# One program block for MLP and experts: the first expert's weights loaded and split, and the routing constants made, during the last MLP

**Trace summary.** How to read it: one execution, slowest core, us unless ns; L and a number is a source line. 1 busy time by engine, 2 the same in 40 slices (tenths; PEclk the granted TensorE clock), 3 DMA queues, 4 the chain that set the end, 5 groups by cost and what they waited for, 6 DMA issues and landing times. The chain is left out here.

```text
span 1143.0 us, 19941 instructions
## 1 busy us (share of the span) xinstructions
PE 1060.0 (93%) x7054; PEld 922.7 (81%) x7055; DVE 521.7 (46%) x1008; ACT 471.1 (41%) x894; POOL 349.9 (31%) x332
## 2 busy tenths in 40 slices
PE   6998999999789999979999998999759999999995
PEld 5765889999579999957999986999647887787784
DVE  4665544544354454434444542222385533245631
ACT  5775534444454444355444433111233533334630
POOL 4455122543303354330434431452120111111121
PEclk9999999999999999999999998999859999999998
DMA  7886051624335262442415212120256443155511
GB/s 160 192 184 179 19 135 48 162 72 122 123 70 115 68 162 73 124 128 63 114 49 141 74 38 79 47 87 15 96 188 247 144 148 115 58 180 180 180 38 34
DMA packets 110649, 127.26 MB, mean 111 GB/s; under 512 B 67213, under 2 KB 67213, under 8 KB 110544
## 3 DMA queue, kind: packets, MB, share of 16 engines
q1 hardware_dynamic: 104480, 114.54, 35.3%
q0 software_dynamic: 3520, 10.75, 2.9%
q10 hardware_dynamic: 2544, 0.59, 0.2%
HBM read 87.90 MB, written 10.22 MB: 86 GB/s over the span
## 5 line engine op out<-in xcount | busy, mean ns | idle before, releaser
L783 ACT ACTIVATE ex<-score_banks,stat 128x576 f32<-128x576 f32 x132 | 97.9, 741 | 183.0 <-DVE stat L920 183.0
L473 POOL CAST w_hi<-stage 128x1024 fp32r<-128x1024 f32 x64 | 66.6, 1041 | 305.8 <-PE mlp_banks L682 260.4
L682 PE MATMUL mlp_banks<-u_hi,w_hi 128*128 128x320 f32 (+1 forms) x512 | 157.0, 307 | 3.1 <-ACT u_hi L833 2.3
L690 PE MATMUL mlp_banks<-hid_hi,w_hi 128*128 128x320 f32 (+1 forms) x512 | 158.1, 309 | 0.8 <-DVE hid_lo L969 0.8
L929 DVE SCALAR_TENSOR_TENSOR ex<-score_banks,stat,ex 128x576 f32<-128x576 f32 x132 | 107.7, 816 | 108.7 <-ACT stat L787 107.1
L478 POOL TENSOR_TENSOR w_lo<-stage,w_hi 128x1024 fp32r<-128x1024 f32 (+1 forms) x70 | 154.1, 2204 | 4.8
L682 PE MATMUL mlp_banks<-u_hi,w_lo 128*128 128x320 f32 (+1 forms) x512 | 151.4, 296 | 0.0
L690 PE MATMUL mlp_banks<-hid_hi,w_lo 128*128 128x320 f32 (+1 forms) x512 | 151.3, 296 | 0.0
L682 PE MATMUL mlp_banks<-u_lo,w_hi 128*128 128x320 f32 (+1 forms) x512 | 151.3, 296 | 0.0
L690 PE MATMUL mlp_banks<-hid_lo,w_hi 128*128 128x320 f32 (+1 forms) x512 | 151.3, 295 | 0.0
L920 DVE TENSOR_REDUCE stat<-score_banks 128x1 f32<-128x576 f32 x132 | 99.4, 753 | 35.8 <-PE score_banks L615 26.9
(11 more groups left out here) (233 smaller groups left out, 1975.0 us busy)
## 6 DMA issues: line engine op xcount, KB each, us to landing
stage<-in_moe_w_ch SPq DMA_DIRECT2D x64, 512.0 KB, 3.6
w_raw<-in_moe_w SPq DMA_DIRECT2D x64, 512.0 KB, 5.5
q_tiles<-q_parts SPq DMA_DIRECT2D x30, 320.0 KB, 4.4
q_tiles<-q_parts SPq DMA_DIRECT2D x60, 160.0 KB, 4.3
k_tiles<-k_parts SPq DMA_DIRECT2D x60, 144.0 KB, 3.5
raw_q<-in_q SPq DMA_DIRECT2D x32, 128.0 KB, 3.2
raw_v<-in_v SPq DMA_DIRECT2D x32, 128.0 KB, 2.7
raw_k<-in_k SPq DMA_DIRECT2D x28, 128.0 KB, 2.7
```

Of the source, the lines that this page charges most:

```text
L473: nc.gpsimd.tensor_copy(w_hi[:, n % RING], stage[:, n % 2]).then_inc(w_upper, 1)
L682: last = nc.tensor.matmul(bank[:, 0:w], ch1(a, g, d, c), of[:, d, cols], start=(d == 0 and n == 0), stop=(d == KC - 1 and n == 2))
L690: last = nc.tensor.matmul(bank[:, 0:w], ch2(a, g, q, c), of[:, q, 0:w], start=(q == 0 and n == 0), stop=(q == QUARTER - 1 and n == 2))
L783: nc.scalar.activation(ex_of(n), score_of(n), ACT.Exp, bias=stat[:, n % 4, 0:1], scale=-1.0).then_inc(exp_done, 1)
```

**Old kernel.**

| what | value |
|---|---|
| measured time, median of 3 | 1145.09 us |
| profiled execution: its own time / span | 1144.81 us / 1143.0 us |
| mean granted TensorE clock | 0.973 |
| PE busy over the span | 1060.0 us (93%) |
| DVE / ACT / POOL busy | 521.7 / 471.1 / 349.9 us |
| PE busy in 800 to 810 / 820 to 830 / 870 to 880 us | 10.00 / 1.27 / 10.00 us |
| granted clock in 800 to 810 / 830 to 840 / 870 to 880 us | 1.00 / 0.50 / 1.00 |
| POOL busy in 780 to 790 / 790 to 810 us | 6.85 / 0.00 us |
| POOL, making the lower part of MLP weights, 128x1024, mean of one | 2.204 us |
| ACT, copying one expert piece, 128x1024 | 1.06 us |
| DVE, subtracting one expert piece, 128x1024 | 1.21 us |

**Computes.**

```python
def _moe_ref(x, U, V, w_ch1, w_ch2):
    xt = x.transpose(0, 2, 1)
    h = xt @ U @ V
    u = x + h.transpose(0, 2, 1)
    ch = np.maximum(u @ w_ch1, 0.0) @ w_ch2     # 512 -> 2048 -> 512
    return (u + ch).astype(np.float32)

def _moe2_ref(x, w_gate, w_local, w1, w2):      # w1: 8 x 512 x 1024, w2: 8 x 1024 x 512
    logits = np.einsum('bsd,de->bse', x, w_gate)
    local_gate = 1.0 / (1.0 + np.exp(-np.einsum('bsd,de->bse', x, w_local).squeeze(-1)))
    for b in range(B):
        prev_e = -1
        for s in range(S):
            fresh_e = int(np.argmax(logits[b, s]))
            if s == 0 or local_gate[b, s] < 0.5: e = fresh_e
            else: e = prev_e if prev_e >= 0 else fresh_e
            prev_e = e
            p = softmax(logits[b, s])
            out[b, s] = p[e] * (np.maximum(x[b, s] @ w1[e], 0.0) @ w2[e])
```

**Change tried.** Both parts now lie in one block, each engine running its part of the MLP and then of the experts with no barrier between. Memory is laid out so that the expert weights' buffers lie over tensors that the last MLP no longer uses, or over none. During the last MLP, SP loads the first expert's eight pieces, ACT makes the upper parts (at eight named tasks), and POOL the lower parts; DVE no longer makes them. POOL makes the routing constants after its last MLP work. One array `weights` holds both experts' halves. The scratch of the routing lies in the second half of it, as before in effect. The output buffer `y` takes the place of `x`, and `gate_part` that of `z_rows`.

```diff
+LAST = NTASK * (B - 1)
+FIRST_UPPER = [LAST + TASKS.index(("channel", k, r, c)) for r in (1, 2) for k in range(2) for c in (1, 3)]
+FIRST_LOAD = STEP_OF[LAST + 2 * KC] + 1
...
+            if FIRST_LOAD <= n < FIRST_LOAD + first_weights.pieces:
+                if n == FIRST_LOAD:
+                    sp.wait_ge(task_done, B * NTASK - NTASK + 1 + 2 * KC)
+                    sp.wait_ge(rows_stored[0], 16 * 3 * (B - 1))
+                    sp.wait_ge(rows_stored[1], 16 * 2 * (B - 1))
+                first_weights.load(sp, n - FIRST_LOAD)
...
+            for t in FIRST_UPPER:
+                if STEP_OF[t] + 1 == n:
+                    first_weights.lower(pool, FIRST_UPPER.index(t))
+        first_weights.constants(pool)
+        pool.wait_ge(dve_task, emptied(BY_DVE, B * NTASK - 1))
...
+            if t in FIRST_UPPER:
+                first_weights.upper(act, FIRST_UPPER.index(t))
...
+    def first_upper(act, piece):
+        act.wait_ge(weight_loaded[piece % IN_FLIGHT], 16 * (piece // IN_FLIGHT + 1))
+        nc.scalar.activation(weights[:, piece * PIECE:(piece + 1) * PIECE], w_raw[:, piece], ACT.Copy).then_inc(weight_upper, 1)
+
+    def first_lower(pool, piece):
+        pool.wait_ge(weight_upper, piece + 1)
+        nc.gpsimd.tensor_tensor(weights[:, W + piece * PIECE:W + (piece + 1) * PIECE], w_raw[:, piece],
+                                weights[:, piece * PIECE:(piece + 1) * PIECE].bitcast(F32), ALU.subtract).then_inc(first_split, 1)
...
-        upper_pieces(0, range(PIECES), 0)
...
-        lower_pieces(0, range(1), 0)
...
-        lower_pieces(0, range(1, KC), 0)
+        dve.wait_ge(first_split, PIECES)
+        dve.sem_inc(weight_split, PIECES)
         x_part(0)
-        lower_pieces(0, range(KC, PIECES), 0)
...
-            attention_and_mlp(nc, ctx, A)
+            mlp, rows_in_memory, rows_left_banks = attention_and_mlp(nc, ctx, keep, A, first_weights)
         with ExitStack() as ctx:
-            experts(nc, ctx, A)
+            moe = experts(nc, ctx, keep, A, first_weights, rows_in_memory, rows_left_banks)
+            block = ctx.enter_context(nc.Block())
+
+            @block.vector
+            def _(dve):
+                mlp[4](dve)
+                moe[4](dve)
```

More of the change, by code:

```diff
@@ L141, with attention_and_mlp @@
 SPLIT_AT = pieces_by_step()
-def attention_and_mlp(nc, ctx, A):
+LAST = NTASK * (B - 1)
+FIRST_UPPER = [LAST + TASKS.index(("channel", k, r, c)) for r in (1, 2) for k in range(2) for c in (1, 3)]
+FIRST_LOAD = STEP_OF[LAST + 2 * KC] + 1
+SPARE = 80
+def attention_and_mlp(nc, ctx, keep, A, first_weights):
     def sb(name, shape, dt=F32):
@@ L149, in sem @@
     def sem(name):
[L150 to L161, removed]
+        return keep.enter_context(nc.semaphore(name))
     et = [sb("et_first", [P, 2, NT, WIDTH[0]]), sb("et_rest", [P, 2, NT, WIDTH[1]])]
@@ L182, in attention_and_mlp @@
     least = sb("least", [P, 1])
+    spare = sb("spare", [P, SPARE])
+    w_hi = sb("w_hi", [P, RING, 1024], F32R)
+    w_lo = sb("w_lo", [P, RING, 1024], F32R)
+    stage = sb("stage", [P, 2, 1024])
+    u_hi = sb("u_hi", [P, KC, S], F32R)
+    u_lo = sb("u_lo", [P, KC, S], F32R)
+    hid_hi = sb("hid_hi", [P, QUARTER, WMAX], F32R)
+    hid_lo = sb("hid_lo", [P, QUARTER, WMAX], F32R)
+    z_rows = sb("z_rows", [P, 2, D])
+    w_gate = sb("w_gate", [P, KC, P // KC])
     tau = sb("tau", [P, 6])
+    z, x = A.z, A.x
+    gate_part = z_rows[:].rearrange("p a d -> p (a d)")[:, 0:S]
     ident, gates = A.ident, A.gates
@@ L287, in attention_and_mlp @@
     Q_STACK, K_STACK = 6 * 16, 4 * 16
-    block = ctx.enter_context(nc.Block())
     def issue_q(eng, p):
@@ L311, in issue_k_stack, with sync @@
         eng.dma_start(k_tiles[top, s, 1].bitcast(F32), k_parts[low, 1].bitcast(F32)).then_inc(k_stacked, 16)
-    @block.sync
-    def _(sp):
+    def sync(sp):
         def load_q_and_k(p):
@@ L423, in _, with gpsimd @@
                     load_piece(i)
[L424 to L429, removed]
+            if FIRST_LOAD <= n < FIRST_LOAD + first_weights.pieces:
[4 more added lines that the diff above has]
+                first_weights.load(sp, n - FIRST_LOAD)
+    def gpsimd(pool):
         done = 0
@@ L539, in _, with rows_in_memory, rows_left_banks, tensor @@
                     low_piece(i, part - 1)
-    @block.tensor
-    def _(pe):
+            for t in FIRST_UPPER:
[3 more added lines that the diff above has]
+        pool.wait_ge(dve_task, emptied(BY_DVE, B * NTASK - 1))
+    def rows_in_memory(pool):
+        pool.wait_ge(rows_stored[0], 16 * 3 * (B - 1))
+        pool.wait_ge(rows_stored[1], 16 * 2 * (B - 1))
+        pool.wait_ge(rows_stored[2], 16 * NT)
+    def rows_left_banks(pe):
+        pe.wait_ge(act_task, emptied(BY_ACT, B * NTASK - 1))
+    def tensor(pe):
         def q_piece(p, c):
@@ L759, in _, with scalar @@
                 task(t)
-    @block.scalar
-    def _(act):
+    def scalar(act):
         def copy_part(p, part):
@@ L836, in task @@
             elif kind == "gate":
+                if k == 0 and b:
+                    act.wait_ge(rows_stored[0], 16 * 3 * b)
+                    act.wait_ge(rows_stored[1], 16 * 2 * b)
                 nc.scalar.copy(gate_part[:, START[k]:START[k] + w], bank[:, 0:w]).then_inc(act_task, 1)
@@ L904, in _, with vector @@
                 task(t)
-    @block.vector
-    def _(dve):
+    def vector(dve):
         def first_low():
@@ L1031, in _, with experts @@
                 task(t)
-def experts(nc, ctx, A):
+        dve.wait_ge(dve_task, emptied(BY_DVE, B * NTASK - 1))
+    return (sync, gpsimd, tensor, scalar, vector), rows_in_memory, rows_left_banks
+def experts(nc, ctx, keep, A, first_weights, rows_in_memory, rows_left_banks):
     def sb(name, shape, dt=F32):
@@ L1043, in sem @@
     def sem(name):
-        return ctx.enter_context(nc.semaphore(name))
+        return keep.enter_context(nc.semaphore(name))
     W1, W2 = KC * F2, (F2 // P) * D
@@ L1054, in experts, with early @@
     w_raw = sb("w_raw", [P, PIECES, PIECE])
[L1055 to L1076, removed]
+    scratch = ExitStack()
+    scratch.enter_context(nc.sbuf_tensor("first_half", [P, 2 * W], F32))
+    def early(name, shape, dt=F32):
+        return scratch.enter_context(nc.sbuf_tensor(name, shape, dt))
     N = B * NT
@@ L1080, in experts @@
     BE = B * E
[L1081 to L1103, removed]
+    won = early("won", [BE, S])
+    rank = early("rank", [BE, S])
+    kept = early("kept", [BE, S])
+    slot = early("slot", [BE, PAD])
+    fresh_keep = early("fresh_keep", [P, NT, 2 * BE])
+    low_hot = early("low_hot", [P, N, P], F32R)
+    hi_hot = early("hi_hot", [P, N, TPAD])
+    moved_row = early("moved_row", [P, N, TPAD], F32R)
+    moved_prob = early("moved_prob", [P, N, TPAD, 2], F32R)
+    a8 = early("a8", [P, N, E])
+    b8 = early("b8", [P, N, E])
+    prob = early("prob", [P, N, E])
+    own = early("own", [P, N, E])
+    c1 = early("c1", [P, N])
+    c2 = early("c2", [P, N])
+    c3 = early("c3", [P, N])
+    slot_of = early("slot_of", [P, N])
+    slot_no = early("slot_no", [P, N], I32)
+    lane_no = early("lane_no", [P, N], I32)
+    at_tile = early("at_tile", [P, N], I32)
+    lane_f = early("lane_f", [P, N])
+    tile_f = early("tile_f", [P, N])
+    prob_of = early("prob_of", [P, N, 2], F32R)
+    scratch.close()
+    weights = sb("weights", [P, 4 * W], F32R)
     table = sb("table", [P, TILES, 2])
@@ L1125, in experts @@
     last_tile = sb("last_tile", [1, 2], I32)
+    order8, edges, tile_no, lane, row_no, same, sooner, lesser, not_last, parity, rowf = A.constants
     LEAST = NTILE // 2 * 2
     HOT_PARTS = 4
-    CONST_ROWS_AT = 4 + 3 + 2 * B - 1 + B - 1 + 1 + 3
+    CONST_ROWS_AT = 1 + 3 + 2 * B - 1 + B - 1 + 1 + 2
     CONSTS_AT = CONST_ROWS_AT + 5 + 1 + E // 2 + 1 + 1
@@ L1135, in experts @@
     hid_lower = sb("hid_lower", [P, FC2, P], F32R)
-    y = sb("y", [P, 2, D])
+    y = A.x
     p_up = pb("p_up", [P, 1024])
     p_turn = pb("p_turn", [P, 1024])
+    p_down = pb("p_down", [P, 2, 512])
     p_x = pb("p_x", [P, 512])
-    p_down = pb("p_down", [P, 2, 512])
     p_small = pb("p_small", [P, 512])
     made = sem("made")
+    slot_made = sem("slot_made")
+    first_split = sem("first_split")
     fresh_made = sem("fresh_made")
@@ L1200, in tiles_in_pairs, with credits, load_weights, sync @@
         return end
-    @block.sync
-    def _(sp):
+    def credits(sp):
         for s, n in ((down_done, 1), (x_split, 1), (relu_done, 1), (hid_split, 1), (hid_turned, 1), (y_ready, 2), (y_free, 2)):
             sp.sem_inc(s, n)
[L1208 to L1219, removed]
+    def load_weights(sp, n):
+        e, piece = divmod(n, PIECES)
+        if n >= IN_FLIGHT:
+            sp.wait_ge(weight_loaded[n % IN_FLIGHT], 16 * (n // IN_FLIGHT))
+        if PIECES <= n < 2 * PIECES:
+            sp.wait_ge(first_split, n - PIECES + 1)
+        elif n >= 2 * PIECES:
+            sp.wait_ge(weight_split, n - PIECES + 1)
+        if piece < KC:
```

(87 more changed lines are left out.)

24 lines of the change are left out of this document (5 added, 19 removed).

**Effect.** The kernel now needs 0.95% less time.

The changed kernel takes 1135.55 us, the median of five runs (1133.18 to 1138.24), beside 1146.51 us for the kernel before: a ratio of 0.9905, with a 95% interval from 0.9881 to 0.9930, so 8.0 to 13.6 us less. The predicted 1137.3 us is 1.75 us above the measured time, and the range (1134.0 to 1139.5) holds it. The gain is another matter: the forecast of 7.8 us less was reckoned from 1145.09 us, the median of the first three runs of the kernel before, and lies just outside the 8.0 to 13.6 us. The profiled execution took 1133.18 us, with a span of 1131.4 us beside 1143.0 us, and a mean granted clock of 0.980 beside 0.973.

What follows compares the result with a forecast made beforehand. TensorE was taken as full up to 820 us and from 873, with a chain of small steps, mostly on DVE, binding between. 5.7 + 0.4 + 1.7 = 7.8 us less gave 1137.3 us, range 1134.0 to 1139.5.

Steps and rivals of the forecast that it cites:

- three terms: Chain from last gates to first up product: earlier scan 5.7 us, slot reading 0.4, x_lower 1.7; sum 7.8 us.
- ScalarE's row copies: Routing start: ACT's row copies until 820.24 us hold the exponential; the scan starts near 821.9, 5.7 us sooner.
- the one ahead of reading the rows' slots: Routing: the weight subtraction at 833.21 us delays reading the transposed slots by some 0.4 us, and goes.
- the three ahead of x_lower: First tile: DVE finishes three weight pieces before x_lower, which starts about 1.7 us late; they go.
- The four behind x_lower: First tile: the lower pieces after x_lower lie under the up product and give nothing.
- The constants and the early loads: Routing: the constants on POOL hardly hold the chain, so moving them adds almost nothing.
- The way to the other side: Last MLP: TensorE waits for pieces or copies queued behind new work; all adds 26 us, about 1163; slower 0.03.
- The step that missed: Routing and first tile: the low clock (0.50) stays; behind the first tile the chain keeps its lengths.

**Why the prediction was right, and what it missed.**

The forecast was 1137.3 us, 7.8 us less than 1145.09, and the kernel took 1135.55 us. The direction, the place and each of its three terms were right. One step missed: that all else would keep its length, with the granted clock of the first tile unchanged. That the time came within 1.75 us is partly luck: against the five runs of the kernel before, with a median of 1146.51 us, the gain was 11.0 us, 3.2 more than forecast, and reckoning from 1145.09 took 1.4 us off the error.

**The main cause.** The wait that the old boundary put between the last MLP and the routing is gone, and it is more than half of the gain. Before, VectorE had the last gates and then sat idle for 6.15 us until the block ended; now it starts the routing at once. With the boundary alone put back into the changed kernel the subtraction that makes `x_lower`, the lower part of the first tile's rows and the last thing that the first up product needs, started 33.7 us behind the last gates instead of 27.9, which is 5.8 us, and the time rose from 1134.7 to 1139.3 us. The forecast put 5.7 us here.

**What the boundary was made of.** With no barrier, but the routing held until the last rows had been stored, VectorE still started 5.93 us behind the gates, beside 6.34 with the barrier and 0.21 without either. Nearly all of the price was this wait for stores that the routing doesn't read; the barrier by itself was 0.4 us. Those stores take 2.1 to 2.3 us each from issue to landing, for 128 to 256 KB, behind row copies that end 3.5 us after the gates: together about the 5.7. The Trainium skill, "DMA: Bandwidth & Descriptors", section "Anatomy of one DMA", gives a DMA a fixed cost of about 2 us, most of it the receipt of the write, for DMAs issued from GpSimd; these stores are SyncE's, and their 2.1 to 2.3 us are close to it, those of 256 KB (2.1) being no longer than the one of 128 KB (2.2 to 2.3). The changed kernel still makes the wait, but on POOL ahead of the first gather, which goes out at 836.1 us, 20 us behind the gates, when the rows have long landed.

**What holds the start now.** The forecast said that ScalarE's row copies would hold the exponential, and with it VectorE's scan over the rows, which started 10.89 us behind the last gates before. They do: the copies end at 819.04 us, the exponential starts at 818.95 (the profile's ends are off by that much), and the scan comes at 820.55, 5.03 us behind the gates. The gain at the scan was 5.86 us, forecast 5.7.

**The subtractions.** Of VectorE's eight subtractions for the first expert's weights the forecast gave 0.4 us to the one ahead of reading the rows' slots and 1.7 to the three ahead of x_lower. The traces show 0.65 and 1.7. Put back alone, all eight cost 2.3 us at x_lower; the median rose by 1.7 us, which the runs do not tell from noise. The four behind x_lower lie under the up product, as was said.

**The constants and the early loads.** Almost nothing was given to them, and in the chain up to x_lower nothing was found: with boundary, subtractions and constants all put back, and the loads and upper parts left early, the stretch was 35.9 us beside 36.0 in the kernel before, and the time 1143.86 beside 1145.86 us, a ratio of 0.9988 whose interval (0.9970 to 1.0007) holds 1. Whether some of these 2.0 us belong to the early loads, the early upper parts or the places in memory is not shown. The constants were put back only together with the boundary; that they would stay off the chain without it is an estimate.

**The way to the other side.** It was that TensorE would wait in the last MLP for POOL or ScalarE. It didn't: from the first batch's gates to the last's both kernels take 520.2 us in their first traces (in the second ones 520.9 before and 519.4 changed), and TensorE is busy for 10.00 of each 10 us from 720 to 810 us. POOL had 9.84 of 10 us taken at its fullest, so little room is left there. Its subtractions of 128x1024 took 2.4 us each; the 2.2 of the forecast was a mean over pieces of two sizes, and changed no term of the 7.8.

**The step that missed.** Up to the first x_lower the chain became 8.1 us shorter (36.0 to 27.9), 0.3 more than forecast. The medians fell by 11.0 and by 10.6 us in two comparisons, so 2.5 to 3 us lie outside the three terms. The forecast assumed that the low clock stays through the first tile and that all behind it keeps its lengths. In two traces of each kernel the mean span fell by 11.8 us: 8.1 up to x_lower, 0.9 from there to the third up product, 0.3 behind that, and 2.4 ahead of the last gates, where the forecast saw no change. So most of the rest lay in front of the routing in these traces. None of it is shown to be a steady gain: with the same places in memory, and the same early loads and upper parts, the last gates came at 815.5 to 817.5 us in four further kernels, beside 815.1 and 815.5 in the changed one and 816.7 and 818.8 before.

Behind the routing the clock was not what the forecast took it to be. The first matmul at the high clock (0.4 us) came 5.7 and 5.6 us after the start of the first up product in two traces of the kernel before, and 3.5 and 4.4 us after it in the changed one. The stretch behind x_lower, up to the third up product, has lengths of its own in each execution: 30.7 and 33.9 us in two traces of the changed kernel, and 33.3 and 33.2 in two of the kernel before. In the first trace of the changed kernel the second up product ran at the high clock throughout and ended 9.89 us behind the first; in the second trace it began at the low clock, and that took 12.68 us; in the first trace of the kernel before, 11.44. The mean granted clock of a run points the same way: 0.9734 over 33 runs of the kernel before and 0.9786 over 9 of the changed one. At two levels of 1.2 and 2.4 GHz that is about 2 x 0.0266 x 1144 = 61 us at the low one, and 2 x 0.0214 x 1133 = 48.5. Of the 12 us less, 8.1 went with the shortened stretch; the other 4, if TensorE was full in them, are worth up to 2 us. That is an estimate from rounded means, it was not tested by itself, and the 0.9 us of the traces behind x_lower are under it. The Trainium skill, "TensorE: Matmul & The Clock Gate", Part 1, says that the number of matmuls that run at the low rate at a start differs between runs of the same kernel; two traces of one program agree, here behind a stretch of small matmuls in the middle of it.

**What stays open.** Whether the 2.5 to 3 us are the clock's, the spread of the stretch ahead of the last gates, or in part a gain from the early loads or the places in memory, as the 2.0 us of the kernel with all three put back, at the clock of the kernel before, would allow. Two kernels with nearly the same first stretch (33.7 with the barrier, 33.3 with the wait for stores) have medians of 1139.3 and 1141.8 us, so a difference of 2.5 us, with overlapping intervals, comes about with no part of the routing chain to explain it. Executions of one program spread by 5 to 8 us (1142.3 to 1150.4 for the kernel before in one comparison). Some of it arises early: over all eight traces the first batch's gates came between 295.2 and 298.0 us, and the last ones between 815.1 and 818.8 us. No kernel that keeps TensorE's clock up through the routing was run.

**What to carry to other kernels.**

Ask what the last wait at a program boundary is for: here it was for stores that the next stage reads only 20 us after it can begin. Taking that wait and the barrier off the start was worth 5.8 us, and of the old 6.3 us from the gates to the routing's first step the barrier itself was 0.4. Work taken off an engine pays only where that engine was awaited: eight subtractions of 1.2 us gave 2.3 us, for pieces of four of them. Sum such terms over a stretch between two marks that repeat from trace to trace (here within 0.1 us), and expect the rest of a kernel whose clock moves to add or take a few microseconds of its own.

**What the runs showed of the hardware.**

The granted clock of one program differs between executions in a stretch where TensorE goes from small, spaced matmuls to full work. These are TensorE's rows of the first and of the second trace of the changed kernel, at the start of the second up product:

```profile
855.68 0.50 PE L1365 MATMUL p_up<-weights,x_upper 128*128 x1 [1.86 <-issue]
856.02 0.39 PE L1365 MATMUL p_up<-weights,x_lower 128*128 x1
```

```profile
855.78 0.79 PE L1365 MATMUL p_up<-weights,x_upper 128*128 x1 [1.84 <-issue]
856.37 0.63 PE L1365 MATMUL p_up<-weights,x_lower 128*128 x1
```

The same matmul takes 0.39 us at the high clock and 0.63 at the low one. In both executions TensorE had done only twelve transposes in some four microseconds before (from 851.46 and 851.57 us on); in one the clock stayed up, in the other it had fallen, and rose again at about 862 us, where two such matmuls together went from 1.05 to 0.62 us:

```profile
860.64 1.05 PE L1365 MATMUL p_up<-weights,x_upper 128*128 x2
861.92 0.62 PE L1365 MATMUL p_up<-weights,x_upper 128*128 x2
```

POOL's subtraction of 128x1024 took about 2.4 us in the last MLP, twice VectorE's 1.2 us, and no wait of TensorE for it shows there.
